# Start-up of a fused attention and feed-forward kernel: another order of the raw weight loads, a second DMA queue for the gate rows, another order of GpSimd's work

## The chip, the cores and the metric

One core of a Trainium2 chip runs the kernel. Five engines work from instruction streams of their own: TensorE (PE; PEld is its weight load), VectorE (DVE), ScalarE (ACT), GpSimd (POOL) and SyncE (SP), which here only issues DMAs. They meet through semaphores. The metric is the device time of one execution in microseconds (us), lower is better.

## The reference

```python
for t in range(S):                                  # q, k, v, o_gate: B=2, H=8, S=768, D=40
    m_new = np.maximum(f_gate[:, :, t] + m, i_gate[:, :, t])
    f_stab = np.exp(f_gate[:, :, t] + m - m_new)
    i_stab = np.exp(i_gate[:, :, t] - m_new)
    C = f_stab[:, :, None, None] * C + i_stab[:, :, None, None] * np.einsum('bhd,bhe->bhde', vt, kt)
    n = f_stab[:, :, None] * n + i_stab[:, :, None] * kt
    h_tilde = np.einsum('bhde,bhe->bhd', C, qt)
    denom = np.maximum(np.abs(np.einsum('bhd,bhd->bh', n, qt)[:, :, None]), 1.0)
    y[:, :, t] = h_tilde / (1.0 + np.exp(-o_gate[:, :, t])) / denom
x = y as (1536 tokens, 320)
x = ((x @ w_a) * (x @ w_b)) @ w_out                 # d_ff = 1536
h = x @ w_in;  out = np.maximum(0.01 * h, h) @ w_out2   # d_ff = 2048
```

A gated linear attention is followed by two feed-forward layers. All is float32.

## The kernel before, in words

The 768 steps are cut into 6 chunks of 128. Chunk 0 of the attention is computed alone, at the head of the program. Then the first layer's work begins: TensorE walks through tiles. A tile is 128 hidden columns (an index j from 0 to 11 in layer one) for a group of one or two chunks of tokens. `project_in(t)` (L1038, 16 matmuls) makes the two products of a tile. ScalarE copies the first one (`copy_product`, L613), VectorE multiplies (L822), ScalarE makes the high part (`hidden_high`, L620), VectorE the low part (L831), and `project_out` (L1062, 8 matmuls for one chunk) runs two tiles later. Between tiles, at places fixed by hand (`START`, `STEP_AT`; tile n has the places 2n and 2n+1), stand the steps of attention for chunks 1 to 5. Chunk 1 starts at place 13, behind tile 6: scores (L907), the state's update (L919), more scores at place 15, then at place 17 the state's part and the weighted sums (L933, L943).

The float32 weights are split in two parts. Raw piece j (576 KB) is loaded into `w_raw` by SP (`load_w1`, L358). ScalarE rounds it to the high part (`w1_high`, L567; piece 0 is done by GpSimd at L507), and GpSimd subtracts to get the low part (`w1_low`, L493). Tile j of the first chunk can't start before piece j's low part is done. In ScalarE's program `w1_high(j)` stands directly behind `copy_product(j - 3)` and ahead of `hidden_high(j - 3)`, so a raw piece that has not landed stops all that ScalarE has to do behind it.

The gates of chunk 0 come as `gate_rows`. Those of the later chunks come twice: by row (`gates_row`, 16 partitions) for the running maximum over all later steps (scan at L771, which raises `pre` to 1), and by chunk (`gates_by_chunk`, 80 partitions). The scan stands in VectorE's program between chunk 0's own gate work and chunk 0's `probs` (L689). Behind `pre` 1, SP sends five pieces of the running maximum (L417); behind `pre` 4 it stores the cumulated gates to memory (`a_scratch`), behind `ea_done` their exponentials (`e_scratch`), and reads both back, broadcast over the partitions, for chunk 1 (`load_a(1)`, `load_e(1)`). ScalarE's `weights` (L534) and GpSimd's `mask` (L469) work on the broadcast. VectorE's `probs` for chunk 1, on which TensorE's second scores wait, need the mask. All of SP's DMAs stand in one program, and a wait of SP holds back all that is behind it.

Of the kernel before, what the change touches and what calls it, by code (L numbers as in the profile page):

```python
# [13 lines left out]
L = P  # L14
# [87 lines left out]
            self.bank = 4 if self.chunks == 1 and self.j % 2 else 1  # L102


def build(nc, gates0_d, gates_d, qk_d, tok_d, o_d, w1_d, w2_d, out_d):
    a_scratch = nc.dram_tensor("a_scratch", (LATER, BH, L), F32, kind="Internal").ap()
    e_scratch = nc.dram_tensor("e_scratch", (LATER, BH, L), F32, kind="Internal").ap()

# [1 line left out]
    with ctx:  # L110
# [211 lines left out]
        def w1_raw(j, width):  # L322
            return w_raw[:, j * W1C + W1H:j * W1C + W1H + width]
# [28 lines left out]
        @block.sync  # L352
        def _(sp):
            def load_qk(c):
                sp.dma_start(qk[:, c % 2], qk_d[c]).then_inc(qk_in[c % 2], 16)

            def load_w1(j):
                sp.dma_start(w1_raw(j, W1H), w1_d[j]).then_inc(raw_in[j], 16)  # L358

            def load_w2(j):  # L360

                if j < EXTRA:
                    sp.wait_ge(xs_ready, x0_parts(NCH))
                    sp.wait_ge(x0_ready, 2 * NCH)
                else:
                    sp.wait_ge(p2_done, TILES1 - NT1 + j - EXTRA + 1)
                if j >= NT1:
                    sp.wait_ge(w_ready, NT1 + j - NT1 + 1)
                sp.dma_start(w2_raw(j), w2_d[j]).then_inc(raw_in[j % NT1], 16)

            def load_a(c):
                if c >= 2:
                    sp.wait_ge(y_ready, 2 * (c - 1))
                sp.dma_start(wexp[:, c % 2], a_scratch[c - 1:c].to_broadcast([P, BH, L])).then_inc(abc_in[c % 2], 16)

            def load_e(c):


                sp.wait_ge(y_ready, 2 * c)
                for b, rows in enumerate((HALF, D)):  # L380
                    sp.dma_start(qdec[half(b, rows)],
                                 e_scratch[c - 1:c, H * b:H * (b + 1)].to_broadcast([rows, H, L])).then_inc(eab_in, 16)

            def load_v(c):
                sp.dma_start(tok[:, BH * D:TOKW], tok_d[c, :, BH * D:TOKW]).then_inc(v_in, 16)

            def load_k(c):
                sp.dma_start(tok[:, 0:BH * D], tok_d[c, :, 0:BH * D]).then_inc(k_in, 16)

            def load_tok(c):  # L390
                sp.wait_ge(y_ready, 2 * c)
                sp.wait_ge(up_ready, c)
                load_v(c)
                load_k(c)

            def load_o(c):
                sp.wait_ge(x0_ready, 2 * c)
                sp.dma_start(ogate[:], o_d[:, c]).then_inc(o_in, 16)

            sp.dma_start(gates0[:], gates0_d).then_inc(gates0_in, 16)  # L400
            sp.dma_start(ogate[:], o_d[:, 0]).then_inc(o_in, 16)
            load_qk(0)
            sp.dma_start(gates_row[0:BH], gates_d.rearrange("g c h t -> h g c t")).then_inc(gates_in, 16)

            sp.wait_ge(gates0_in, 16)
            load_v(0)
            load_w1(0)
            load_w1(1)
            load_w1(2)
            sp.dma_start(gates_ch[0:LBH].rearrange("p (g t) -> p g t", t=L),  # L410
                         gates_d.rearrange("g c h t -> (c h) g t")).then_inc(gates_ch_in, 16)
            load_k(0)
            sp.wait_ge(pre, 1)
            for c in range(LATER):

                first = (c + 1) * L - 1
                sp.dma_start(m_ch[c * BH:(c + 1) * BH, 0:L + 1], m_run[0:BH, first:first + L + 1]).then_inc(m_in, 16)  # L417
            load_w1(3)
            load_qk(1)
            load_w1(4)  # L420
            load_w1(5)
            sp.wait_ge(pre, 4)
            sp.dma_start(a_scratch.rearrange("c h t -> (c h) t"), a_cum[0:LBH]).then_inc(a_out, 16)
            sp.wait_ge(ea_done, 1)
            sp.dma_start(e_scratch.rearrange("c h t -> (c h) t"), ea[0:LBH]).then_inc(e_out, 16)
            sp.wait_ge(a_out, 16)
            load_w1(6)
            load_a(1)
            load_w1(7)
            sp.wait_ge(e_out, 16)  # L430
            load_e(1)
            load_o(1)
            for j in range(8, NT1):
                load_w1(j)
            load_a(2)
            load_tok(1)
            for c in range(2, NCH):

                sp.wait_ge(s_ready, 2 * (c - 1))
                if c > 2:  # L440
                    sp.wait_ge(qdec_ready, c - 2)
                load_qk(c)
                load_e(c)
                load_o(c)
                load_tok(c)
                if c + 1 < NCH:
                    load_a(c + 1)
            for j in range(NT2):
                load_w2(j)
            for g in range(N2):  # L450
                for u in range(2):
                    sp.wait_ge(out_copied[u], 2 * (g + 1))
                    sp.dma_start(out_d[2 * g + u], y_out[:, 2 * u:2 * u + 2]).then_inc(y_stored, 16)
            sp.wait_ge(y_stored, 2 * N2 * 16)

        @block.gpsimd
        def _(pool):
# [33 lines left out]
            def w1_low(j):  # L491
                pool.wait_ge(w_high, j + 1)
                nc.gpsimd.tensor_tensor(w1_part(j, 1, 0, W1L), w1_raw(j, W1L), w1_part(j, 0, 0, W1L).bitcast(F32),  # L493
                                        ALU.subtract).then_inc(w_ready, 1)

            def w2_split(j):
# [9 lines left out]
            pool.wait_ge(raw_in[0], 16)  # L506
            nc.gpsimd.tensor_scalar(w1_part(0, 0, 0, W1H), w1_raw(0, W1H), 1.0, 1.0, ALU.mult,  # L507
                                    ALU.mult).then_inc(w_high, 1)
            for j in range(6):
                w1_low(j)  # L510
            k_decayed(0)
            for j in range(6, 10):
                w1_low(j)
            for c in START:
                for n in range(4):
                    mask(c, n)
                q_decayed(c)
                if c < NCH - 1:
                    state_decayed(c)
                    k_decayed(c)  # L520
                if c == 1:
                    for j in range(10, NT1):
                        w1_low(j)
            for j in range(NT2):
                w2_split(j)

# [1 line left out]
        def _(act):  # L528
# [34 lines left out]
            def w1_high(j):  # L563

                act.wait_ge(w_high, j)
                act.wait_ge(raw_in[j], 16)
                nc.scalar.activation(w1_part(j, 0, 0, W1H), w1_raw(j, W1H), ACT.Identity).then_inc(w_high, 1)  # L567

            act.wait_ge(o_in, 16)
            nc.scalar.activation(ogate[:], ogate[:], ACT.Sigmoid).then_inc(o_done, 1)  # L570
            for k, n in enumerate(QUARTERS0):
# [5 lines left out]
                                 bias=a_cum0[0:BH, L - 1:L]).then_inc(pre0, 1)  # L577
            yt_copy(0, 0)
            yt_copy(0, 1)
            w1_high(1)  # L580
            for b in range(B):
                x0_high(0, slice(b * L, (b + 1) * L), 2 * b)
            w1_high(2)
# [310 lines left out]
        def _(pe):  # L894
# [99 lines left out]
            weighted_sum(0, 1)  # L994
            transpose_y(0, 0)
            transpose_y(0, 1)
            keep_warm(3, ident, ident, 0)
            transpose_x0(0, (0,))
            keep_warm(3, ident, ident, 0)
            transpose_x0(0, (1,))  # L1000
# [153 lines left out]
```

## Time and profile before

| | us |
|---|---|
| median of 3 runs | 442.67 (442.02 to 443.35) |
| the profiled execution's own time | 443.0 |
| its span, first to last instruction | 441.3 |
| TensorE busy | 427.5 |
| VectorE, ScalarE, GpSimd busy | 197.7, 172.6, 105.8 |

TensorE is busy for 97% of the span, at a granted clock of 1.00 in every slice. The profiled execution is 0.33 us above the median of the three runs, and its time is 1.7 us longer than its span.

### The profile page before, as it was taken

The numbers are of one execution on the slowest core, as the hardware profiler recorded it, in microseconds if no ns is written. First come the engines' busy times: TensorE is split into PE (matmuls) and PEld (weight loads), VectorE is DVE, ScalarE is ACT, GpSimd is POOL, SyncE is SP. The second block draws the span as 40 slices with busy tenths as digits, with TensorE's granted clock in tenths as the row PEclk, the third lists the DMA queues.
The fourth block names the chain that finished last, engine by engine and source line by source line (L and its number), as shares of the span: only waits on it lengthen the run. The fifth ranks groups of instructions, "written<-read, shape, count | busy, mean of one in ns | idle before, by whom it ended". The sixth has DMA issues, their size and how long they took to land.

```text
span 441.3 us, 7413 instructions
## 1 busy us (share of the span) xinstructions
PE 427.5 (97%) x2951; PEld 377.7 (86%) x2951; DVE 197.7 (45%) x353; ACT 172.6 (39%) x353; POOL 105.8 (24%) x87
## 2 busy tenths in 40 slices
PE   7887799999999999999999999999999999999997
PEld 5787799999988888888888888999999999999996
DVE  5541575857356445534322226333344333433342
ACT  5655746372473253223322225333333333333332
POOL 1767935050050030039544440000000000000000
PEclk9999999999999999999999999999999999999999
DMA  8969425343132210051221210000010000010001
GB/s 283 316 254 360 168 70 163 131 175 141 38 142 113 68 62 2 1 163 68 62 70 65 66 34 0 1 0 1 1 61 1 1 0 1 3 58 0 1 1 59
DMA packets 11372, 35.36 MB, mean 80 GB/s; under 512 B 1298, under 2 KB 3522, under 8 KB 9930
## 3 DMA queue, kind: packets, MB, share of 16 engines
q1 hardware_dynamic: 11338, 34.90, 22.8%
q8 instruction: 23, 0.38, 0.3%
q14 instruction: 11, 0.09, 0.1%
HBM read 32.80 MB, written 2.05 MB: 79 GB/s over the span
## 4 chain that ended last, share of the span: by engine, by line
PE 85%; DMA 6%; DVE 2%; SPq 2%; ACT 1%; issue 1%; POOL 1%; ACTq 0%; DVEq 0%
PE banks L1038 46%; PE banks L1076 19%; PE banks L1062 14%; DMA w_raw<-w 4%; PE banks L907 2%; PE banks L943 2%; DMA gates_row<-gates 1%; DVE o_gate L706 1%; PE banks L933 1%; PE banks L961 1%; PE banks L919 1%; SPq L417 1%; PE banks L951 1%; POOL w_slots L493 1%; ACT weights L534 0%
## 5 line engine op out<-in xcount | busy, mean ns | idle before, releaser
L1038 PE MATMUL banks<-x_parts,w_slots 128*128 128x512 f32 (+1 forms) x984 | 196.2, 350 | 4.0 <-ACT a_copy L613 3.9
L1038 PEld LDWEIGHTS banks<-x_parts,w_slots 128*128 128x128 f32 x984 | 158.6, 189 | 27.2 <-POOL w_slots L493 2.6
L613 ACT ACTIVATE a_copy<-banks 128x512 f32<-128x512 f32 (+1 forms) x96 | 52.1, 542 | 131.2 <-PE banks L1038 131.0
L620 ACT ACTIVATE hidden_high<-banks 128x512 fp32r<-128x512 f32 (+1 forms) x96 | 52.2, 544 | 102.1 <-DVE banks L822 62.2
L831 DVE TENSOR_TENSOR hidden_low<-banks,hidden_high 128x512 fp32r<-128x512 f32 (+1 forms) x96 | 60.0, 625 | 69.1 <-ACT hidden_high L620 66.8
L824 DVE SCALAR_TENSOR_TENSOR banks<-banks,a_copy 128x512 f32<-128x512 f32 x48 | 33.6, 700 | 69.8 <-ACT a_copy L613 69.8
L1062 PE MATMUL banks<-hidden_high,w_slots 128*128 128x256 f32 (+1 forms) x240 | 64.7, 343 | 0.0
L822 DVE TENSOR_TENSOR banks<-banks,a_copy 128x256 f32<-128x256 f32 (+1 forms) x48 | 27.0, 563 | 82.6 <-PE banks L1038 74.9
L1076 PE MATMUL banks<-w_slots,hidden_high 128*128 128x320 f32 x216 | 47.8, 308 | 0.0
L1062 PE MATMUL banks<-hidden_low,w_slots 128*128 128x256 f32 (+1 forms) x144 | 47.4, 336 | 0.0
L1062 PEld LDWEIGHTS banks<-hidden_high,w_slots 128*128 128x128 f32 x240 | 41.3, 190 | 5.2 <-issue 0.6
L1038 PE MATMUL banks<-x_parts,w_slots_extra 128*128 128x512 f32 x168 | 41.9, 391 | 0.0
L1076 PEld LDWEIGHTS banks<-w_slots,hidden_high 128*128 128x128 f32 x216 | 37.2, 188 | 1.9
L1076 PE MATMUL banks<-w_slots_extra,hidden_high 128*128 128x320 f32 x168 | 37.2, 308 | 0.0
L1038 PEld LDWEIGHTS banks<-x_parts,w_slots_extra 128*128 128x128 f32 x168 | 30.8, 188 | 5.6
L1076 PE MATMUL banks<-w_slots,hidden_low 128*128 128x320 f32 x108 | 33.4, 309 | 0.0
L469 POOL TENSOR_SCALAR_AFFINE_SELECT weights<-weights 128x512 f32<-128x512 f32 x20 | 12.5, 634 | 80.5 <-ACT weights L534 80.5
L493 POOL TENSOR_TENSOR w_slots<-w_raw,w_slots 128x1088 fp32r<-128x1088 f32 x12 | 30.1, 2521 | 5.9 <-ACT w_slots L567 5.7
L1076 PEld LDWEIGHTS banks<-w_slots_extra,hidden_high 128*128 128x128 f32 x168 | 29.0, 188 | 1.6
L1062 PEld LDWEIGHTS banks<-hidden_low,w_slots 128*128 128x128 f32 x144 | 27.3, 189 | 2.9
L1076 PE MATMUL banks<-w_slots_extra,hidden_low 128*128 128x320 f32 x84 | 26.0, 309 | 0.0
L534 ACT ACTIVATE weights<-weights,per_step 128x128 f32<-128x128 f32 x80 | 24.7, 392 | 0.0
(109 smaller groups left out, 336.6 us busy)
## 6 DMA issues: line engine op xcount, KB each, us to landing
w_raw<-w SPq DMA_DIRECT2D x12, 576.0 KB, 9.0
qk_buf<-qk SPq DMA_DIRECT2D x6, 1024.0 KB, 8.0
weights<-a_scratch SPq DMA_DIRECT2D x5, 1024.0 KB, 7.2
w_raw<-w SPq DMA_DIRECT2D x9, 352.0 KB, 2.9
w_raw_extra<-w SPq DMA_DIRECT2D x7, 352.0 KB, 5.7
tok_buf<-tok SPq DMA_DIRECT2D x6, 336.0 KB, 3.6
o_gate<-og SPq DMA_DIRECT2D x6, 320.0 KB, 2.9
tok_buf<-tok SPq DMA_DIRECT2D x6, 320.0 KB, 4.4
```

Of the source, the lines that this page charges most:

```text
L469: nc.gpsimd.affine_select(out=w, in_=w, compare_op=ALU.is_ge, fill=0.0, base=0, pattern=[[0, HU], [1, L]], channel_multiplier=-1).then_inc ...
L493: nc.gpsimd.tensor_tensor(w1_part(j, 1, 0, W1L), w1_raw(j, W1L), w1_part(j, 0, 0, W1L).bitcast(F32), ALU.subtract).then_inc(w_ready, 1)
L534: ins = nc.scalar.activation(wexp[:, c % 2, h], wexp[:, c % 2, h], ACT.Exp, bias=per_step[:, 0, c - 1, h:h + 1])
L613: act.activation(acp[:, 0:t.size], banks[:, t.bank if t.layer else 0, 0:t.size], ACT.Identity).then_inc(copy_done, 1)
L620: act.activation(hh[:, t.n % 3, 0:t.size], banks[:, t.bank, 0:t.size], ACT.Identity).then_inc(high_done, 1)
L822: ins = nc.vector.tensor_tensor(h, h, a, ALU.mult)
L824: ins = nc.vector.scalar_tensor_tensor(out=h, in0=h, scalar=0.01, in1=a, op0=ALU.mult, op1=ALU.max)
L831: nc.vector.tensor_tensor(hl[:, t.n % 3, 0:t.size], banks[:, t.bank, 0:t.size], hh[:, t.n % 3, 0:t.size].bitcast(F32), ALU.subtract).then_ ...
L907: ins = nc.tensor.matmul(banks[:, s_bank(c, j, b), x * L:(x + 1) * L], qk[rows, c % 2, 0, h], qk[rows, c % 2, 1, h], start=True, stop=True)
L1038: ins = nc.tensor.matmul(banks[:, bank, 0:t.size], w, xs[:, xi, t.cols], start=(n == 0), stop=(n == len(terms) - 1))
L1062: ins = nc.tensor.matmul(out_tile(t, kc), lhs, rhs[:, 0:t.size], start=(clears and n == 0), stop=(t.last and n == len(pairs) - 1), skip_gr ...
L1076: ins = nc.tensor.matmul(banks[:, OUT[i], 0:DM], h[:, i * P:(i + 1) * P], w[part][:, KC * P:W2C], start=(t.j == 0 and n == 0), stop=(t.las ...
```

## The change

SP waits for `o_in` (chunk 0's output gate) instead of `gates0_in` ahead of the first weights. Raw pieces 3 to 6 are loaded in a row behind the running maximum's pieces, ahead of `load_qk(1)` and of the wait for `pre` 4; later pieces move up by one place. The later gates are laid out in memory on the host, so that each partition reads one run (5120 bytes by row, 1024 bytes by chunk) instead of runs of 512 bytes, and the load by row is issued by ScalarE's queue at the start of its program. GpSimd makes the high part of piece 1, which ScalarE did before. The masks, `q_decayed` and `state_decayed` of chunk 1 move ahead of the last low parts. One warming matmul goes.

```diff
-            sp.dma_start(gates_row[0:BH], gates_d.rearrange("g c h t -> h g c t")).then_inc(gates_in, 16)
-
-            sp.wait_ge(gates0_in, 16)
+
+            sp.wait_ge(o_in, 16)
             load_v(0)
             load_w1(0)
             load_w1(1)
             load_w1(2)
-            sp.dma_start(gates_ch[0:LBH].rearrange("p (g t) -> p g t", t=L),
-                         gates_d.rearrange("g c h t -> (c h) g t")).then_inc(gates_ch_in, 16)
+            sp.dma_start(gates_ch[0:LBH], gates_ch_d).then_inc(gates_ch_in, 16)
             load_k(0)
             sp.wait_ge(pre, 1)
...
-            load_w1(3)
+            for j in range(3, 7):
+                load_w1(j)
             load_qk(1)
-            load_w1(4)
-            load_w1(5)
             sp.wait_ge(pre, 4)
             sp.dma_start(a_scratch.rearrange("c h t -> (c h) t"), a_cum[0:LBH]).then_inc(a_out, 16)
+            load_w1(7)
             sp.wait_ge(ea_done, 1)
             sp.dma_start(e_scratch.rearrange("c h t -> (c h) t"), ea[0:LBH]).then_inc(e_out, 16)
             sp.wait_ge(a_out, 16)
-            load_w1(6)
             load_a(1)
-            load_w1(7)
+            load_w1(8)
...
-            for j in range(6):
+            w1_low(0)
+            pool.wait_ge(raw_in[1], 16)
+            nc.gpsimd.tensor_scalar(w1_part(1, 0, 0, W1H), w1_raw(1, W1H), 1.0, 1.0, ALU.mult,
+                                    ALU.mult).then_inc(w_high, 1)
+            for j in range(1, 7):
                 w1_low(j)
             k_decayed(0)
-            for j in range(6, 10):
+            w1_low(7)
+
+            mask(1, 0)
+            mask(1, 1)
+            w1_low(8)
+            mask(1, 2)
+            mask(1, 3)
+            q_decayed(1)
+            state_decayed(1)
+            for j in range(9, NT1):
                 w1_low(j)
-            for c in START:
+            k_decayed(1)
+            for c in range(2, NCH):
...
+            act.dma_start(gates_row[0:BH], gates_row_d).then_inc(gates_in, 16)
             act.wait_ge(o_in, 16)
...
-            w1_high(1)
...
-            keep_warm(3, ident, ident, 0)
+            keep_warm(2, ident, ident, 0)
```

On SP's program, from the pieces of the running maximum to the loads behind chunk 1's gates, this stands before (w_raw is a raw weight piece, weights the broadcast for chunk 1 or 2):

```order
9 L417 DMA m_by_chunk<-m_run 16x129 x5
10 L358 DMA w_raw<-w1 128x1152
11 L355 DMA qk_buf<-qk 128x2048
12 L358 DMA w_raw<-w1 128x1152 x2
13 L423 DMA a_scratch<-a_cum 80x128
14 L425 DMA e_scratch<-ea 80x128
15 L358 DMA w_raw<-w1 128x1152
16 L374 DMA weights<-a_scratch 128x2048
17 L358 DMA w_raw<-w1 128x1152
```

and this after, in the same place of the program:

```order
8 L415 DMA m_by_chunk<-m_run 16x129 x5
9 L358 DMA w_raw<-w1 128x1152 x4
10 L355 DMA qk_buf<-qk 128x2048
11 L420 DMA a_scratch<-a_cum 80x128
12 L358 DMA w_raw<-w1 128x1152
13 L423 DMA e_scratch<-ea 80x128
14 L374 DMA weights<-a_scratch 128x2048
15 L358 DMA w_raw<-w1 128x1152
```

Before `a_scratch` three pieces (3, 4, 5) were issued, now four (3 to 6); piece 7 has moved from behind `load_a(1)` to between the two stores, and piece 8 stands where piece 7 stood.

On GpSimd, from the first raw piece to the end of chunk 1's work (L507 is a high part, L493 low parts, L469 masks, L476 `k_decayed`, L482 `q_decayed`, L487 `state_decayed`), this stands before:

```order
11 L507 TENSOR_SCALAR w_slots<-w_raw 128x1152
12 L493 TENSOR_TENSOR w_slots<-w_raw,w_slots 128x1088 x6
13 L476 TENSOR_TENSOR tok_buf<-tok_buf,per_step 128x640
14 L493 TENSOR_TENSOR w_slots<-w_raw,w_slots 128x1088 x4
15 L469 AFFINE_SELECT weights<-weights 128x512 x4
16 L482 TENSOR_TENSOR q_decayed<-qk_buf,q_decayed 104x1024
17 L487 TENSOR_TENSOR state_dec<-state,ea_state 104x336
18 L476 TENSOR_TENSOR tok_buf<-tok_buf,per_step 128x640
19 L493 TENSOR_TENSOR w_slots<-w_raw,w_slots 128x1088 x2
```

and this after, where the lines are 3 lower up to L490:

```order
11 L504 TENSOR_SCALAR w_slots<-w_raw 128x1152
12 L490 TENSOR_TENSOR w_slots<-w_raw,w_slots 128x1088
13 L508 TENSOR_SCALAR w_slots<-w_raw 128x1152
14 L490 TENSOR_TENSOR w_slots<-w_raw,w_slots 128x1088 x6
15 L473 TENSOR_TENSOR tok_buf<-tok_buf,per_step 128x640
16 L490 TENSOR_TENSOR w_slots<-w_raw,w_slots 128x1088
17 L466 AFFINE_SELECT weights<-weights 128x512 x2
18 L490 TENSOR_TENSOR w_slots<-w_raw,w_slots 128x1088
19 L466 AFFINE_SELECT weights<-weights 128x512 x2
20 L479 TENSOR_TENSOR q_decayed<-qk_buf,q_decayed 104x1024
21 L484 TENSOR_TENSOR state_dec<-state,ea_state 104x336
22 L490 TENSOR_TENSOR w_slots<-w_raw,w_slots 128x1088 x3
```

Ten low parts stood ahead of the first mask of chunk 1, now eight do, and one more stands between the second and the third mask.

At the head of ScalarE's program, up to the first tile's copy, this stands after (before, there was no DMA in it, and one more L567 stood ahead of the first x_parts row):

```order
1 L577 DMA gates_row<-gates_by_row 16x1280
2 L579 ACT_TABLE_LOAD
3 L579 ACTIVATE o_gate<-o_gate 128x640
4 L583 ACT_TABLE_LOAD
5 L583 ACTIVATE weights<-banks 128x512 x4
6 L585 ACTIVATE w_state_row<-w_row,a_cum 16x128
7 L560 ACTIVATE y_transposed<-banks 106x512 x2
8 L567 ACTIVATE x_parts<-banks 128x2x128
9 L569 ACTIVATE x_parts<-banks 64x128
10 L567 ACTIVATE x_parts<-banks 128x2x128
11 L569 ACTIVATE x_parts<-banks 64x128
12 L575 ACTIVATE w_slots<-w_raw 128x1152
```

The first weight piece that ScalarE rounds is now piece 2, behind chunk 0's output.

## Rows read from the trace of the kernel before

**Rows 1.** The page's first part: TensorE's busy time, share of the span, instructions

```profile
PE 427.5 (97%) x2951; PEld 377.7 (86%) x2951; DVE 197.7 (45%) x353; ACT 172.6 (39%) x353; POOL 105.8 (24%) x87
```

**Rows 2.** Windows: us, busy (x) of PE, PEld, DVE, ACT, POOL, clock, DMA share, GB/s

```profile
0.00:18.07 18.07, 13.89 (x125) 10.74 (x125) 10.80 (x33) 8.84 (x16) 7.22 (x11) 1.00 0.84 282
18.07:56.24 38.17, 31.93 (x334) 30.06 (x334) 15.71 (x39) 24.32 (x54) 30.41 (x17) 1.00 0.72 266
56.24:441.30 385.06, 381.72 (x2496) 336.87 (x2494) 171.18 (x283) 139.41 (x285) 68.12 (x60) 1.00 0.16 52
```

**Rows 3.** Waits of TensorE: in total us, times, longest

```profile
PE banks L1038 <- ACT a_copy L613: 3.9, 4, 1.2
PE banks L907 <- DVE weights L689: 2.4, 1, 2.4
```

**Rows 4.** Timeline of TensorE: start us, us, what, idle before and its releaser

```profile
18.07 6.07 PE L1038 MATMUL banks<-x_parts,w_slots 128*128 128x256 f32 x48
...
24.82 0.28 PE L1062 MATMUL banks<-hidden_low,w_slots 128*128 128x256 f32 x1
25.71 2.15 PE L1038 MATMUL banks<-x_parts,w_slots 128*128 128x256 f32 x16 [0.61 <-ACT a_copy L613]
...
49.18 1.16 PE L907 MATMUL banks<-qk_buf 64*128 64x128 f32 x16 [2.38 <-DVE weights L689]
```

**Rows 5.** Groups from 18 to 56.3 us: ScalarE's roundings, busy, mean, idle before

```profile
L567 ACT ACTIVATE w_slots<-w_raw 128x1152 fp32r<-128x1152 f32 x10 | 11.6, 1162 | 8.6 <-DMA w_raw<-w 8.6
```

**Rows 6.** Timeline of ScalarE: pieces 7 and 8, then eight exponentials

```profile
35.67 1.16 ACT L567 ACTIVATE w_slots<-w_raw 128x1152 fp32r<-128x1152 f32 x1 [2.48 <-DMA w_raw<-w]
...
39.52 1.17 ACT L567 ACTIVATE w_slots<-w_raw 128x1152 fp32r<-128x1152 f32 x1 [2.14 <-DMA w_raw<-w]
...
44.77 2.44 ACT L534 ACTIVATE weights<-weights,per_step 128x128 f32<-128x128 f32 x8
```

**Rows 7.** Timeline of SP's issues: a_scratch, piece 6, load_a(1)

```profile
22.72 0.34 SPq L423 DMA_DIRECT2D a_scratch<-a_cum  x1
...
25.69 0.43 SPq L358 DMA_DIRECT2D w_raw<-w  x1
26.16 0.43 SPq L374 DMA_DIRECT2D weights<-a_scratch  x1
```

**Rows 8.** Windows of 2 us, columns as in rows 2

```profile
4.00:6.00 2.00, 1.95 (x16) 1.32 (x18) 1.56 (x5) 1.59 (x2) 0.00 (x0) 1.00 1.00 406
6.00:8.00 2.00, 1.09 (x12) 0.20 (x4) 0.00 (x0) 1.32 (x3) 0.00 (x0) 1.00 1.00 235
...
24.00:26.00 2.00, 1.39 (x12) 1.21 (x11) 0.83 (x3) 2.00 (x5) 1.45 (x2) 1.00 0.03 9
```

**Rows 9.** Timeline of GpSimd: a low part, chunk 1's masks, then q_decayed

```profile
44.69 2.53 POOL L493 TENSOR_TENSOR w_slots<-w_raw,w_slots 128x1088 fp32r<-128x1088 f32 x1 [1.42 <-ACT w_slots L567]
47.17 2.39 POOL L469 TENSOR_SCALAR_AFFINE_SELECT weights<-weights 128x512 f32<-128x512 f32 x4
49.53 2.40 POOL L482 TENSOR_TENSOR q_decayed<-qk_buf,q_decayed 104x1024 f32<-104x1024 f32 x1
```

**Rows 10.** Timelines of DVE and TensorE around chunk 0's scores

```profile
8.51 1.54 DVE L771 TENSOR_TENSOR_SCAN m_run<-gates_row,m_run 16x640 f32<-16x640 f32 x1 [2.88 <-DMA gates_row<-gates]
9.98 2.45 DVE L689 TENSOR_TENSOR weights<-banks,weights 128x512 f32<-128x512 f32 x4
...
8.01 2.06 PE L907 MATMUL banks<-qk_buf 64*128 64x128 f32 x32 [0.93 <-DMA qk_buf<-qk]
11.37 2.27 PE L943 MATMUL banks<-weights,tok_buf 128*42 128x128 f32 x32 [1.31 <-DVE weights L689]
```

**Rows 11.** DMA issues one by one: KB, us from issue to landing

```profile
gate_rows<-gates SPq DMA_DIRECT2D x1, 128.0 KB, 2.1
...
gates_row<-gates SPq DMA_DIRECT2D x1, 80.0 KB, 6.3
...
tok_buf<-tok SPq DMA_DIRECT2D x1, 320.0 KB, 9.4
...
a_scratch<-a_cum SPq DMA_DIRECT2D x1, 40.0 KB, 2.5
```

More of the change, by code:

```diff
@@ L102, in __init__, with build @@
             self.bank = 4 if self.chunks == 1 and self.j % 2 else 1
-def build(nc, gates0_d, gates_d, qk_d, tok_d, o_d, w1_d, w2_d, out_d):
+def build(nc, gates0_d, gates_row_d, gates_ch_d, qk_d, tok_d, o_d, w1_d, w2_d, out_d):
     a_scratch = nc.dram_tensor("a_scratch", (LATER, BH, L), F32, kind="Internal").ap()
@@ L432, in _ @@
             load_o(1)
-            for j in range(8, NT1):
+            for j in range(9, NT1):
                 load_w1(j)
@@ L508, in _ @@
                                     ALU.mult).then_inc(w_high, 1)
-            for j in range(6):
+            w1_low(0)
[3 more added lines that the diff above has]
+            for j in range(1, 7):
                 w1_low(j)
             k_decayed(0)
-            for j in range(6, 10):
+            w1_low(7)
[6 more added lines that the diff above has]
+            state_decayed(1)
+            for j in range(9, NT1):
                 w1_low(j)
-            for c in START:
+            k_decayed(1)
+            for c in range(2, NCH):
                 for n in range(4):
@@ L520, in _ @@
                     k_decayed(c)
-                if c == 1:
-                    for j in range(10, NT1):
-                        w1_low(j)
             for j in range(NT2):
@@ L1121 @@
     gates0 = np.tile(gates[:, 0].transpose(1, 0, 2).reshape(BH, 2 * L), (P // BH, 1))
+    gates_row = gates[:, 1:].transpose(2, 0, 1, 3).reshape(BH, 2 * LATER * L)
+    gates_ch = gates[:, 1:].transpose(1, 2, 0, 3).reshape(LBH, 2 * L)
     qk = np.stack([x.reshape(B, H, NCH, L, D).transpose(2, 0, 4, 1, 3) for x in (k, q)], axis=3)
@@ L1144 @@
     arrays, aps = {}, []
-    for name, a in (("gates0", gates0), ("gates", gates[:, 1:]), ("qk", qk), ("tok", tok), ("og", og), ("w1", w1),
-                    ("w2", w2)):
+    for name, a in (("gates0", gates0), ("gates_by_row", gates_row), ("gates_per_chunk", gates_ch), ("qk", qk),
+                    ("tok", tok), ("og", og), ("w1", w1), ("w2", w2)):
         arrays[name] = np.ascontiguousarray(a)
```

## The prediction

> **What bounds the kernel now.** I read the busy times first. TensorE is busy for 427.5 of 441.3 us [rows 1], so whatever the change gives must come out of the 13.8 us in which it is not. The busy times by stretch then say where these lie [rows 2]: 4.2 us before the first tile of layer one (18.07 less 13.89), 6.2 us from there to 56.24 us, where tile 9 starts (38.17 less 31.93), and 3.3 us in all the rest, about as much as the last outputs' copies and stores take. The granted clock is 1.00 throughout. So the question is only what the first 56 us become; what is won there moves everything behind it forward, because TensorE is then the bound without a break.
>
> The waits of TensorE name two releasers in that stretch [rows 3]: four waits of a project_in for ScalarE's copy, 3.9 us in all (tiles 3, 5, 6 and 7), and one of 2.4 of chunk 1's second scores for VectorE. Together with rounding, the 6.24 of above. The ends of matmuls are modelled: the last one before a gap is given 0.28 us, while 48 of them in a row take 6.07, 0.126 each [rows 4]. So each of the five gaps is really about 0.14 longer than the record has it, and the loss is 6.24 + 5 x 0.14 = 6.9 us.
>
> Why is the copy late? ScalarE's group of roundings (w1_high) sat 8.6 us idle for raw pieces that had not landed [rows 5], in four waits, the last two 2.48 and 2.14 us for pieces 7 and 8 [rows 6]. The hidden_high and the next copy, for which TensorE waits, stand behind that in its program. Why are the pieces late? SP issued piece 6 only at 25.69, behind its waits for the gates [rows 7], and meanwhile the 16 DMA engines had almost nothing to do: share 0.03 from 24 to 26 us [rows 8]. The gap of 2.4 has another cause. The masks of chunk 1 started at 47.17, right behind a low part that had itself waited 1.42 and then ran 2.53 [rows 9]. That one low part in front is as much as the gap.
>
> **The change, part by part.** I write T0 for the start of the first tile, 18.07 now.
>
> *The gate rows.* They took 6.3 us to land [rows 11]; VectorE waited 2.88 for them up to 8.51, and the scan behind them (1.54) held back probs, which ran from 9.98. The first weighted sum needs two of the four probs (2.45 / 4 = 0.6 each) and started at 11.37 [rows 10]. Issued first in ScalarE's program, about 1 us, they should be there before VectorE has finished chunk 0's own gate work at 5.6 (8.51 less 2.88): the first load on SP's queue took 2.1 us [rows 11]. The scan then ends at 7.2. Bounds: if qk(0) still lands at 8.0, the scores end at 10.07 and the second probs at 10.7, which is 0.6 us won. If qk(0) lands by 7.1, where TensorE began to wait (8.01 less 0.93), the scores end at 9.15, the second probs at 9.9, and 1.4 us are won. The engines moved 406 GB/s in the 2 us before 6.0, and only 235 at a share of 1.00 in the next two [rows 8], when the gate rows' 160 pieces of 512 bytes were due; these pieces go, and the weights are issued 1.5 us later, behind the landing of the 320 KB output gate. Both leave the engines to qk(0). I take 1.2 us, nearer the upper end. From the weighted sum to T0 it is one chain of copies, transposes and VectorE work, so T0 becomes 16.9.
>
> *First weights.* Their later issue and one more high part on GpSimd (as many elements as ScalarE's rounding, 1.16 [rows 6]) must not delay tile 1. With raw piece 0 at 10.7, where GpSimd took it up in the trace, 1.2 + 2.5 + 1.2 + 2.5 gives 18.1 for the low part of piece 1, against T0 + 2.0 = 18.9. Cost 0 under that cover; if piece 0 came 1.5 us later, TensorE would lose 0.7. The next low part follows ScalarE's rounding of piece 2 at T0: T0 + 3.7, wanted at T0 + 4.0. The warming matmul stood in a stretch in which TensorE waits for VectorE's x0: 0, and at most 0.1 gained.
>
> *Raw pieces.* TensorE's pace without gaps: 2.0 per project_in (16 x 0.126), 1.0 per project_out, 0.6 for the turned gates. So tile 5 starts at T0 + 6.1 + 1.0 + 2.0 + 0.6 + 1.0 + 2.0 + 1.0 = T0 + 13.6; its first product is done 1.0 later, the copy 0.4 behind that, and ScalarE wants piece 8 at T0 + 15 = 31.9. In the same way it wants piece 7 at T0 + 12 and piece 4 at T0 + 3.7. With `pre` at 1 by 7.2, SP sends the running maximum's five pieces as soon as it has issued k(0), and pieces 3 to 6 from about 10.4. All bytes up to and with qk(1) are 7.4 MB; at 400 GB/s from 2.2 us on they have landed by 22, pieces 4 and 6 by 17 and 20. Both waits go. Piece 7 is issued right behind a_scratch, at 21.5 (22.72 less 1.2), and lands by 25; its wait goes. Piece 8 now stands directly behind load_a(1), as piece 7 did, which landed at 35.7 [rows 6]. load_a(1) needs a_scratch written (2.5 us [rows 11]), so it is issued at 24.4 instead of 26.16, 1.8 earlier, and one piece less (0.59 MB, 1.4 us) is in front of it: 32.5. ScalarE would wait 0.6 there, but it has slack: behind it come hidden_high (0.4), eight exponentials (2.44) and the copy of tile 6, wanted when tile 7 is due. That is T0 + 13.6 + 2 x 3.0 + 1.9 (chunk 1's first scores and the update) = T0 + 21.4 = 38.3, so 33.7 is early enough. If piece 8 gains nothing and lands at 35.7, the copy is done at 35.7 + 1.2 + 0.4 + 2.4 + 0.4 = 40.1, a loss of 2 us. The four gaps give 3.9 + 4 x 0.14 = 4.4 us, 2.4 at that bound.
>
> *GpSimd's order.* Chunk 1's first two masks now follow low part 7. If ScalarE takes piece 8 at T0 + 15.6, their exponentials end at T0 + 19.6 and the masks 0.6 later. The copy of tile 6, the next rounding, hidden_high and VectorE's low part end at T0 + 21.9, two probs at T0 + 23.1, and the second scores are due at T0 + 24.4: no wait, 2.38 + 0.14 = 2.5 us won. If mask or probs came 2.5 us later than this, half of it would be lost. What is late next? Low part 8 sits behind the masks: T0 + 20.2 + 2.5 = T0 + 22.7, wanted by tile 8 at T0 + 25.5. The other masks, q_decayed (2.4) and state_decayed (0.8) end at T0 + 27.6, wanted at T0 + 28.5; low part 9 at T0 + 30.1, wanted by tile 9 at T0 + 31.3 (38.17 less 6.9). It fits, with about 1 us in hand. k_decayed(1), now behind three low parts, ends at T0 + 36.4, wanted by the update in tile 12, T0 + 43.
>
> Sum: 6.9 for the gaps (T0 to tile 9) and 1.2 for the head, 8.1 us. Against the profiled execution's 443.0 this is 434.9; that execution was 0.33 above the median of the three, so 434.6.
>
> **The rivals.**
> *A, as forecast*: both parts, 434.6, itself from 433.4 to 435.3.
> *B, the gate rows bring nothing at the head*: they share the 16 engines with qk(0), which are full from 4 to 8 us [rows 8], and land near 8.5 again. Then only the gaps count: 442.7 - 6.9 = 435.8, or 436.4 if pieces 3 to 6 stay late too. Against it: they are issued before the bulk, not behind it. The Trainium skill, page "DMA: Bandwidth & Descriptors", section "Issuing engines are not separate DMA queues", says that DMAs of all engines run on the same 16 engines and interleave, so that a second issuing engine saves only the time of the issue; by that rule alone B holds. The trace can't decide it, since it has one issuing queue.
> *C, something is still late*: piece 8, or GpSimd's low parts with their 1 us in hand, cost 1 to 4 us of the 8.1: 435.6 to 438.6. For it speaks that piece 8's slack of 1.2 us rests on a landing 3.2 us earlier than its predecessor's.
> *D, the waits merely move*: the DMA total is the bound and tile 9 starts as late as before, within 1.3 us of 442.7. Against it stands the idle stretch of the engines at 24 to 26.
> *E, slower*: ScalarE's queue is served last. The scan stands ahead of probs in VectorE's program, so each microsecond that the gate rows land behind 8.5 moves T0, and `pre` 1 with it. If they landed only behind the first backlog, at 14.7 (k(0), 9.4 us behind its issue at 5.3 [rows 11]), T0 would lose 6.2, pieces 3 to 6 would be issued at 19 and the gaps would not close: 445 to 448. It decides from a landing at about 14 us on. No row suggests one.
>
> **How the numbers follow.** Chances: A 0.48, B 0.20, C 0.20, D 0.06, E 0.06. The range of 433.4 to 438.8 holds A, B and nearly all of C. A measurement can tell 0.3%, 1.3 us, from no change: A, B and C are faster than 441.3, D the same, E slower.
>
> **What would show it.** Gate rows landed before 5.6 us and the first weighted sum near 10; the first tile near 17; no idle time of ScalarE ahead of a rounding beyond about 0.6 at piece 8; the DMA share above 0.9 from 24 to 26 us; no gap of TensorE at the second scores; tile 9 at 48 to 49. What would make it wrong: a late qk(0), piece 1's low part behind tile 1, or a mask that still waits behind a low part.

## The result

| | before | changed |
|---|---|---|
| median, us | 443.01 (442.02 to 444.56, 4 runs) | 436.71 (436.31 to 438.45, 4 runs) |
| ratio of the times, 95% interval | | 0.9862 (0.9823 to 0.9902) |
| profiled execution, own time and span | 443.0, 441.3 | 436.31, 434.6 |

The change makes the kernel 1.4% faster, and a ratio of 1 lies outside the interval. The forecast was 434.6 with a range of 433.4 to 438.8: the time lies in the range, 2.1 us above the point. The profiled execution of the changed kernel is the fastest of its four runs, 0.40 us below their median.

The busy times of the changed kernel in the three stretches that answer to [rows 2], cut again at the start of the first tile and of tile 9:

```profile
0.00:18.42 18.42, 14.83 (x123) 11.27 (x123) 10.91 (x33) 7.79 (x14) 8.24 (x12) 1.00 0.91 328
18.42:49.55 31.13, 31.13 (x334) 29.90 (x334) 15.81 (x39) 24.37 (x54) 28.09 (x17) 1.00 0.80 295
49.55:434.60 385.05, 381.72 (x2496) 336.83 (x2494) 171.30 (x283) 139.51 (x285) 70.55 (x61) 1.00 0.16 52
```

The middle stretch holds the same 334 matmuls and has shrunk from 38.17 to 31.13 us, all of it busy: 7.04 us won. The last one is the same to 0.01. The first one is 0.35 us longer. Together -6.69, the difference of the spans (441.3 and 434.6).

TensorE's timeline, against [rows 4], has no wait left between the tiles, nor at chunk 1's second scores (L1046 is project_in, L915 the scores):

```profile
18.42 6.08 PE L1046 MATMUL banks<-x_parts,w_slots 128*128 128x256 f32 x48
...
25.29 2.08 PE L1046 MATMUL banks<-x_parts,w_slots 128*128 128x256 f32 x16
...
39.43 2.17 PE L1046 MATMUL banks<-x_parts,w_slots 128*128 128x256 f32 x16
...
42.49 1.16 PE L915 MATMUL banks<-qk_buf 64*128 64x128 f32 x16
...
49.55 2.18 PE L1046 MATMUL banks<-x_parts,w_slots 128*128 128x256 f32 x16
```

Of ScalarE's waits for raw pieces, 8.6 us in [rows 5], one is left, for piece 8, and it ends early enough to be covered. GpSimd's first masks stand before low part 8, against [rows 9]:

```profile
34.42 1.17 ACT L575 ACTIVATE w_slots<-w_raw 128x1152 fp32r<-128x1152 f32 x1 [1.13 <-DMA w_raw<-w]
```

```profile
37.09 0.64 POOL L466 TENSOR_SCALAR_AFFINE_SELECT weights<-weights 128x512 f32<-128x512 f32 x1 [1.17 <-ACT weights L542]
38.26 0.63 POOL L466 TENSOR_SCALAR_AFFINE_SELECT weights<-weights 128x512 f32<-128x512 f32 x1 [0.53 <-ACT weights L542]
38.86 2.54 POOL L490 TENSOR_TENSOR w_slots<-w_raw,w_slots 128x1088 fp32r<-128x1088 f32 x1
```

The head went the other way. Its DMA issues one by one (KB, us to landing), and the timelines of VectorE and TensorE, against [rows 10, 11]:

```profile
gate_rows<-gates SPq DMA_DIRECT2D x1, 128.0 KB, 3.1
gates_row<-gates_by_row ACTq DMA_DIRECT2D x1, 80.0 KB, 3.0
...
qk_buf<-qk SPq DMA_DIRECT2D x1, 1024.0 KB, 7.0
```

```profile
3.97 0.42 DVE L760 TENSOR_TENSOR_SCAN m_run<-gate_rows 128x128 f32<-128x128 f32 x1 [1.01 <-DMA gate_rows<-gates]
...
6.53 1.53 DVE L779 TENSOR_TENSOR_SCAN m_run<-gates_row,m_run 16x640 f32<-16x640 f32 x1
9.99 0.69 DVE L697 TENSOR_TENSOR weights<-banks,weights 128x512 f32<-128x512 f32 x1 [1.93 <-PE banks L915]
10.89 1.89 DVE L697 TENSOR_TENSOR weights<-banks,weights 128x512 f32<-128x512 f32 x3 [0.20 <-PE banks L915]
```

```profile
8.71 2.06 PE L915 MATMUL banks<-qk_buf 64*128 64x128 f32 x32 [0.21 <-DMA qk_buf<-qk]
11.72 2.27 PE L951 MATMUL banks<-weights,tok_buf 128*42 128x128 f32 x32 [0.95 <-DVE weights L697]
```

The later gates' rows landed at 3.8, as forecast, and their scan was over at 8.1 instead of 10.05. But chunk 0's own gate rows, issued at 0.80 in both kernels, took 3.1 us instead of 2.1, and qk(0) took 7.0 instead of 6.3. VectorE waited 1.01 us, TensorE's chunk 0 work began later, and VectorE, free early, now waited for the scores. The 0.35 us by itself is no firm figure: in the five profiles with the head of the kernel before, the first tile starts between 17.81 and 18.41 (18.07 in [rows 4], and four in the table below). The later landing of the gate rows is firm, 3.1 us in both profiles of the full change and 2.0 to 2.4 in the twelve others.

### The profile page after: what moved, and what is told of

It reads as the page before. It is cut to its first block, busy times and chain, and to the rows that moved or that the text cites. A ratio compares the mean times of both kernels' runs of the same rounds, so it can differ in the third digit from the quotient of the medians.

```text
span 434.6 us, 7408 instructions
## 1 busy us (share of the span) xinstructions
PE 427.7 (98%) x2949; PEld 378.0 (87%) x2949; DVE 198.0 (46%) x353; ACT 171.7 (40%) x352; POOL 106.9 (25%) x88
## 4 chain that ended last, share of the span: by engine, by line
PE 93%; DVE 3%; DMA 2%; issue 1%; ACT 1%; SPq 0%; DVEq 0%
PE banks L1046 50%; PE banks L1084 19%; PE banks L1070 15%; PE banks L915 3%; PE banks L951 2%; DMA qk_buf<-qk 2%; DVE o_gate L714 1%; PE banks L941 1%; PE banks L969 1%; PE banks L927 1%; PE banks L959 1%; DVE x L736 0%; DVE banks L730 0%; ACT hidden_high L628 0%; DVE banks L830 0%
## 5 line engine op out<-in xcount | busy, mean ns | idle before, releaser
L1046 PE MATMUL banks<-x_parts,w_slots 128*128 128x512 f32 (+1 forms) x984 | 196.0, 350 | 0.1
L1046 PEld LDWEIGHTS banks<-x_parts,w_slots 128*128 128x128 f32 x984 | 158.7, 189 | 22.8 <-issue 0.4
L1046 PE MATMUL banks<-x_parts,w_slots_extra 128*128 128x512 f32 x168 | 41.9, 391 | 0.0
L1046 PEld LDWEIGHTS banks<-x_parts,w_slots_extra 128*128 128x128 f32 x168 | 30.8, 188 | 5.6
L490 POOL TENSOR_TENSOR w_slots<-w_raw,w_slots 128x1088 fp32r<-128x1088 f32 x12 | 30.1, 2530 | 1.3 <-ACT w_slots L575 1.1
L1070 PEld LDWEIGHTS banks<-hidden_low,w_slots 128*128 128x128 f32 x144 | 27.3, 189 | 2.9
```

Of the source, the lines that this page charges most:

```text
L1046: ins = nc.tensor.matmul(banks[:, bank, 0:t.size], w, xs[:, xi, t.cols], start=(n == 0), stop=(n == len(terms) - 1))
L1070: ins = nc.tensor.matmul(out_tile(t, kc), lhs, rhs[:, 0:t.size], start=(clears and n == 0), stop=(t.last and n == len(pairs) - 1), skip_gr ...
```

## The experiments

Each kernel was timed in five rounds beside the kernel before, four kernels to a chip. There were six runs of each, twelve of GpSimd's order alone. The ratios are to the kernel before, whose median was 444.69, 443.87 and 443.70 us in the three groups (four, four and four rows of the table). "First tile" and "piece 8" are from each kernel's one profiled execution, whose own time stands in the column "profiled"; piece 8 is the moment at which ScalarE took it up and, in brackets, how long it had waited for the landing. The full change ran only in the first group. The intervals of the seven kernels from "later rows by SP behind qk(0)" to "and piece 1 by ScalarE" all overlap that of the full change, so their times do not tell them from it, and what is said of them is read from one execution each.

| kernel | median (lowest to highest) | ratio (95%) | profiled | first tile | piece 8 |
|---|---|---|---|---|---|
| raw order alone | 439.75 (437.28 to 440.78) | 0.9887 (0.9839 to 0.9936) | 440.39 | 17.99 | 35.41 (2.54) |
| GpSimd's order alone | 440.43 (437.80 to 442.65) | 0.9917 (0.9881 to 0.9953) | 438.33 | 17.81 | 37.23 (1.97) |
| raw and GpSimd order | 436.06 (435.70 to 436.79) | 0.9818 (0.9775 to 0.9861) | 435.97 | 18.08 | no wait |
| the full change again | 437.02 (436.62 to 437.60) | 0.9840 (0.9794 to 0.9887) | 436.62 | 18.72 | no wait |
| later rows by SP behind qk(0) | 438.01 (436.03 to 440.40) | 0.9870 (0.9821 to 0.9919) | 440.40 | 17.99 | 37.90 (5.04) |
| ScalarE's load behind chunk 0's gates | 436.58 (435.57 to 439.23) | 0.9846 (0.9801 to 0.9891) | 436.71 | 18.30 | 35.56 (2.33) |
| the same, SP waits for gates0_in | 437.06 (436.16 to 439.61) | 0.9857 (0.9813 to 0.9902) | 436.91 | 18.97 | 35.82 (1.98) |
| later rows by SP, SP waits for gates0_in | 437.37 (435.83 to 438.33) | 0.9851 (0.9809 to 0.9894) | 437.24 | 17.91 | 36.09 (3.31) |
| later rows as SP's second load | 436.46 (435.24 to 437.17) | 0.9845 (0.9813 to 0.9876) | 437.17 | 17.63 | 36.08 (3.58) |
| and pieces 3, 4 ahead of `pre` 1 | 436.20 (435.72 to 436.47) | 0.9839 (0.9809 to 0.9869) | 436.05 | 17.99 | 34.71 (1.68) |
| and piece 1 by ScalarE | 435.85 (435.06 to 436.57) | 0.9832 (0.9798 to 0.9866) | 435.79 | 17.90 | no wait |
| raw and GpSimd order, once more | 437.15 (436.38 to 440.23) | 0.9879 (0.9840 to 0.9918) | 440.23 | 18.41 | 37.71 (4.43) |

**The parts alone.** First the raw pieces' new order, on the kernel before.

```diff
-            load_w1(3)
+            for j in range(3, 7):
+                load_w1(j)
             load_qk(1)
-            load_w1(4)
-            load_w1(5)
...
+            load_w1(7)
...
-            load_w1(6)
             load_a(1)
-            load_w1(7)
+            load_w1(8)
...
```

> Kernel before with SP's new order of the raw pieces alone. Theory (the gaps add up): the four gaps ahead of project_in (3.86 us recorded, 4.4 real) close, the gap at chunk 1's second scores stays at about 2.4 us because low part 9 still stands ahead of the masks; tile 9 starts at about 51.8 instead of 56.24, ratio 0.990. Rival (one bound): the raw pieces are all of it, the mask comes early too once ScalarE is early; the whole 6.9 us, tile 9 at 49.3, ratio 0.984.

The waits of TensorE behind 18 us in it (total, times, longest) show that the theory's pattern holds: the four waits for ScalarE's copy are down to one, the one for the masks is as before.

```profile
PE banks L906 <- DVE weights L688: 2.4, 1, 2.4
PE banks L1037 <- ACT a_copy L612: 0.5, 1, 0.5
```

But tile 9 started at 53.62, not at 51.8. Half a microsecond is the wait that is left, because piece 8 landed at 35.4. The rest is TensorE's clock: the granted clock (third column from the end) fell behind the gap of 2.4 us.

```profile
38.00:42.00 4.00, 3.49 (x58) 3.28 (x57) 0.86 (x2) 4.00 (x13) 2.58 (x2) 1.00 1.02 420
42.00:46.00 4.00, 1.61 (x14) 1.40 (x14) 2.04 (x4) 2.62 (x7) 4.00 (x6) 0.88 1.00 408
46.00:50.00 4.00, 4.00 (x31) 3.78 (x29) 1.77 (x4) 2.64 (x5) 4.00 (x4) 0.70 0.14 59
```

That is 4 x 0.12 + 4 x 0.30 = 1.7 us of full clock lost, a part of it while the engine stood idle anyway. The ratio of 0.989 fits the theory's 0.990; the rival's 0.984 is just inside the interval too, but the wait that stayed speaks against it. The theory had no loss of clock in it, and the kernel before loses clock in many of its runs too (last section). Runs of equal clock, 0.999 or above, give the same: 437.28 and 437.41 against a median of 441.89, a ratio of 0.990.

Then GpSimd's order alone, on the kernel before.

```diff
...
+            w1_low(7)
+
+            mask(1, 0)
+            mask(1, 1)
+            w1_low(8)
+            mask(1, 2)
+            mask(1, 3)
+            q_decayed(1)
+            state_decayed(1)
+            for j in range(9, NT1):
                 w1_low(j)
...
```

> Kernel before with GpSimd's new order alone (piece 1's high part stays with ScalarE). Theory: the gap at the second scores (2.38 recorded, 2.5 real) closes, the four others stay; tile 9 at about 53.7, ratio 0.994. Rival: with the raw pieces late, ScalarE's exponentials and low part 9, now behind q_decayed, are the bound: less than 1 us gained, tile 9 above 55.2, ratio above 0.998.

The wait of the scores was gone, and two of the four waits for the copy, 1.9 us together, were seen. Tile 9 started at 51.49, earlier than 53.7, since this execution had its pieces earlier than the one shown of before: ScalarE took up piece 8 at 37.23, not at 39.52. It is also one of the faster of the twelve (438.33, where the median is 440.43). The ratio of 0.992 is nearer the theory's 0.994 than the rival's 0.998, which its interval leaves out.

Both together, on the kernel before:

> Kernel before with SP's new raw order and GpSimd's new order, and nothing of the head (gate rows, wait, piece 1, warming matmul). Theory: all five gaps close, 6.9 us, first tile at 18.07, tile 9 at 49.2, and it is 0.3 us faster than the full change, whose head cost 0.35 us in its trace. Rival: the head's edits carry part of the gain, because without an early start of the running maximum pieces 3 to 6 come 2 us later and piece 4 still makes ScalarE wait: tile 9 at 50 or later, slower than the full change by 1 us or more.

The full change again, on the same chip:

> The full change again, on the same chip as the three parts. Theory (its head is not faster): first tile at 18.4 again, gate rows of chunk 0 landed 3.1 us after their issue, tile 9 at 49.5, ratio 0.985. Rival (the late landing of chunk 0's gate rows was chance of one execution): they land after 2.1 us as before, first tile near 17.4, tile 9 near 48.5.

All gaps closed in both. The first tile of the two orders alone was at 18.08 and tile 9 at 49.22, 31.14 us apart, as in the full change. The full change had its first tile at 18.72 and chunk 0's gates landed after 3.1 us a second time, so that landing is no chance. Its median was 0.96 us above that of the two orders, whose six times all lie below 436.8. The head's rival fell with that: in this group none of the gain needed its edits. The late piece 4 did not show either: with pieces 3 to 6 issued from 13.2, not 11.3, ScalarE waited for none of them.

**Which edit makes the head late.** The load goes back to SP, behind qk(0), with its long runs:

```diff
             load_qk(0)
+            sp.dma_start(gates_row[0:BH], gates_row_d).then_inc(gates_in, 16)
...
-            act.dma_start(gates_row[0:BH], gates_row_d).then_inc(gates_in, 16)
```

> Full change, but the later gates' rows (long runs kept) are issued by SP behind qk(0) again. Theory (the second queue's load, issued at the same instant as chunk 0's gate rows, holds those back by 1.0 us): they land 2.1 us after their issue again, VectorE's first scan starts at 3.0 instead of 3.97, the first tile at 17.7 to 18.1. Rival (SP's longer wait for the output gate is what makes qk(0) late): chunk 0's gates are early, but qk(0) still lands 7.0 us or more after its issue (8.7 us), and the first tile stays at 18.4 or later.

VectorE's first scan started at 2.99 and the first tile came at 17.99, qk(0) after 6.2 us: the second queue's load, issued in the same instant, had held back the gate rows. SP's longer wait had not. For qk(0) the profiles split in the same way: it took 6.8 to 7.3 us in the four kernels in which ScalarE's queue issued the rows, and 5.4 to 6.6 in the ten with SP's queue alone. But the time did not get better (438.01). The rows landed after 6.2 us as in the kernel before, so the scan ended at 10.0, pieces 3 to 6 were issued from 13.18, and piece 8 came at 37.9. In TensorE's timeline the price is one gap ahead of tile 7, and a clock that halves behind it (this execution, 440.40, is the slowest of the six):

```profile
42.08 2.92 PE L1046 MATMUL banks<-x_parts,w_slots 128*128 128x256 f32 x16 [3.01 <-ACT a_copy L621]
```

```profile
42.00:44.00 2.00, 1.92 (x13) 1.95 (x14) 1.11 (x3) 2.00 (x5) 2.00 (x2) 0.78 1.01 406
44.00:46.00 2.00, 2.00 (x11) 2.00 (x11) 1.43 (x4) 2.00 (x8) 1.80 (x3) 0.50 1.05 434
46.00:48.00 2.00, 2.00 (x22) 1.68 (x21) 0.87 (x3) 1.97 (x4) 2.00 (x2) 0.87 0.41 166
```

So the early rows seem to pay not at the head but by letting the DMA stream start earlier; how far that is shown is taken up below. Next, ScalarE's queue is kept and its load waits:

```diff
+            act.wait_ge(gates0_in, 16)
             act.dma_start(gates_row[0:BH], gates_row_d).then_inc(gates_in, 16)
```

> Full change, but ScalarE issues its load only when chunk 0's gate rows have landed. Theory of the second queue: chunk 0's gates land after 2.1 us, the later rows by 6 to 7 us, the first tile between 17.2 and 17.8, 0.6 to 1.2 us faster than the full change. Rival (SP's wait): qk(0) lands at 8.7 or later, scores start there, first tile at 18.1 to 18.4, 0 to 0.3 us faster.

Chunk 0's gates were there after 2.1 us again. But the rows, issued at 2.9 and now behind qk(0) in time, took 5.8 us:

```profile
gates_row<-gates_by_row ACTq DMA_DIRECT2D x1, 80.0 KB, 5.8
```

On SP's queue, behind the same load, it was 6.0 to 6.6. Here the second queue did not pass the bulk. The theory had the rows at 6 to 7 and the first tile at 17.2 to 17.8; it was 18.30. In these runs what counted was the moment of the issue, not the queue: issued at 0.80, ahead of the bulk, the rows were there after 3.0 us. The traces agree with what the Trainium skill says on the page "DMA: Bandwidth & Descriptors", section "Issuing engines are not separate DMA queues": DMAs of all issuing engines run on the same 16 DMA engines and interleave, and a second one saves only the time of the issue.

The same with SP's old wait:

> As the run before it, and SP waits for gates0_in again instead of o_in. Theory of the second queue: nothing more is gained by it, or 0.3 us is lost, since the weights then share the engines with qk(0). Rival (SP's wait): qk(0) lands at 8.0 instead of 8.7 and the first tile comes another 0.5 to 0.7 us earlier.

The first tile came at 18.97, 0.7 later: with the weights issued at 3.4 the rows took 6.4 us and qk(0) 6.9. In these two profiles SP's longer wait is worth having; in the pair with the rows on SP's queue (17.99 with it, 17.91 without) it is not. So the wait is not shown to matter. And SP's queue with SP's old wait:

> The later gates' rows by SP (long runs), and SP waits for gates0_in: of the head's edits only the long runs, GpSimd's share of piece 1 and the warming matmul remain. Both theories: first tile within 0.2 us of the 18.08 of raw and GpSimd order alone, time 436.0 to 436.3 where that one had 436.06. If the long runs matter, the rows land before 8.5 and the first tile is up to 0.5 us earlier.

First tile 17.91 and rows after 6.1: with runs of 512 bytes, too, they landed after 6.0 to 6.6 us in five profiles, so no gain of the long runs by themselves is shown. The median of 437.37 was above the forecast; in the profiled execution (437.24) piece 8 came at 36.1 and left a gap of 1.28 us.

**Another place.** The rows by SP, as its second load, ahead of the bulk:

```diff
             sp.dma_start(gates0[:], gates0_d).then_inc(gates0_in, 16)
+            sp.dma_start(gates_row[0:BH], gates_row_d).then_inc(gates_in, 16)
             sp.dma_start(ogate[:], o_d[:, 0]).then_inc(o_in, 16)
...
-            act.dma_start(gates_row[0:BH], gates_row_d).then_inc(gates_in, 16)
```

> Full change, but the later gates' rows (long runs) are issued by SP as its second load, right behind chunk 0's gate rows and ahead of the output gate and qk(0). Theory (what counts is the place ahead of the bulk, not the queue): chunk 0's gates land 2.1 us after their issue, the later rows within 3 us of theirs, the scan is over by 7.3, the first tile at 17.6 to 18.1, pieces 3 to 6 are issued from about 10.5, piece 8 has landed by 34.5; 436.0 with little spread. Rival (only a second queue passes the bulk): the rows land near 8 again, pieces 3 to 6 are issued at 13, piece 8 makes ScalarE wait 2 us or more, 437 to 438 with a spread of 3 us.

The first two loads landed 2.3 us after their issues, and the first tile came at 17.63, the earliest of all (the two kernels that follow have the same first loads, and 17.99 and 17.90):

```profile
gate_rows<-gates SPq DMA_DIRECT2D x1, 128.0 KB, 2.3
gates_row<-gates_by_row SPq DMA_DIRECT2D x1, 80.0 KB, 2.3
```

The rival fell: these rows needed no second queue. But the theory's piece 8, landed by 34.5, did not come true either. Pieces 3 to 6 were issued from 11.84, since SP had waited for the output gate until 5.4, and piece 8 came at 36.08 in the profiled execution and left a gap of 1.54 us. Two pieces ahead of the wait for `pre` 1:

```diff
             load_k(0)
+            load_w1(3)
+            load_w1(4)
             sp.wait_ge(pre, 1)
...
-            for j in range(3, 7):
+            for j in range(5, 7):
```

> As the run before it, and raw pieces 3 and 4 are issued ahead of the wait for pre 1. Theory (the start of the DMA stream sets when piece 8 lands): share above 0.95 from 12 to 18 us, piece 8 another 1 us earlier, ScalarE never waits for a piece; 435.8 and the smallest spread. Rival (the landing of piece 8 is set by load_a(1) and what is issued behind 24 us): no change of piece 8, same time as the run before it within 0.3 us.

DMA share was 1.01 to 1.04 from 12 to 18 us and piece 8 came 1.4 us earlier, though ScalarE still waited 1.68 us for it, and the six times lie within 0.8 us, the smallest spread of the twelve. The median moved by 0.26 us, which the spread does not tell from nothing, and which is what the rival said. One execution of each can't decide between the two: in the full change piece 8 moved by 2.7 us from one profile to the next (34.4 and 31.7). Last, piece 1 back to ScalarE (`w1_high(1)` in its old place):

> As the run before it, and piece 1's high part is made by ScalarE again. Theory: GpSimd's share of piece 1 was covered (its low parts had 1 us in hand), no difference within 0.2 us. Rival: the 1.16 us on GpSimd are what makes the full change slower than raw and GpSimd order alone; 0.5 us or more faster than the run before it.

0.35 us faster, with ranges that overlap; neither theory's number is shown. This is the best median of all, 435.85, and its interval overlaps that of the full change. The two orders alone, once more:

> Raw and GpSimd order alone, once more, beside the others. Theory (its good time of 436.06 came of its earlier first tile, and its piece 8 can be as late as in the kernels whose rows come by SP behind qk(0)): first tile at 18.1, median 436 to 437 and single times above 437. Rival (it has an advantage of its own): all times below 436.8 as the first time.

This time two of six times were at 440. The profiled execution is one of them: piece 8 came at 37.7, one gap opened ahead of tile 7, and the clock fell behind it:

```profile
41.89 3.66 PE L1044 MATMUL banks<-x_parts,w_slots 128*128 128x256 f32 x16 [2.39 <-ACT a_copy L619]
```

```profile
40.00:44.00 4.00, 2.11 (x10) 2.15 (x11) 1.34 (x3) 4.00 (x13) 3.10 (x3) 0.74 1.00 390
44.00:48.00 4.00, 4.00 (x36) 3.75 (x36) 2.28 (x6) 3.97 (x10) 3.79 (x4) 0.83 0.51 206
```

The same kernel had no wait at piece 8 in its other profile. Its first good median was partly luck. The ten times of the full change lie between 436.31 and 438.45, the twelve of the two orders alone between 435.70 and 440.23; the full change did not run beside them the second time.

## Why the prediction was right, and where it was wrong

- *The five gaps, 6.9 us*: right. 7.04 us, and 31.14 in the two orders alone. That each recorded gap hides about 0.14 us more behind the modelled end of a matmul was needed for that: the recorded 6.24 would have been 0.8 too small.
- *Their split*: right in kind. The raw order alone left the 2.4 us at the scores, GpSimd's order alone removed it. That the parts add up to 4.4 and 2.5 is not shown to the microsecond, as executions of one kernel differ by more.
- *The raw pieces*: pieces 4, 6 and 7 without a wait, as forecast. Piece 8 was taken up at 34.42 instead of 32.5, between the forecast and its bound of 35.7. With T0 at 18.42 the slack reached to 35.2, so it cost nothing in this execution. The experiments bear this slack out: it lets piece 8 be T0 + 16.8 (33.7 less 16.9), and in the six profiles of the new raw order with a gap ahead of tile 7 the gap, with 0.14 added, is what piece 8 came later than that, to 0.05 us (3.15 us where it was taken up at 37.90 and T0 was 17.99). The share from 24 to 26 us was 0.74, not above 0.9, and from 22 to 24 it was 0.16: the pieces up to qk(1) had landed by about 22, as forecast, but SP's wait for `pre` 4 moved with the first tile, from the forecast 21.5 to 23.07. Since `a_scratch` then landed after 1.5 us and not 2.5, `load_a(1)` went out at 24.59, as forecast. The missing 1.9 us lie in the last step: one piece less in front of piece 8 was to save 1.4 us of the 9.0 that piece 7 had needed from its issue in the kernel before. It was 9.4 us here and 6.4 in the second profile, so the size of that term is open.
- *First weights, piece 1, warming matmul at nothing*: borne out, tile 1 did not wait. The high part of piece 1 took 1.16 us on GpSimd and its low part ended at 18.5.
- *The gate rows, 1.2 us won at the head*: wrong, and in sign: the first tile came 0.35 us later, 0.65 in the second profile. The step that failed is the one that said of the moved loads that "both leave the engines to qk(0)" and put no price on the rows beside chunk 0's own. The rows did come by 3.8, and the scan did leave VectorE's way. But chunk 0's gate rows landed 1.0 us later and qk(0) 0.7 later, and these two, not the scan, then set the start of the scores. The choice of 1.2 between the bounds of 0.6 and 1.4 was too high as well: in the three kernels whose rows come second on SP's queue nothing is held back, and yet the first tile is only 0.1 to 0.4 us earlier than 18.07: TensorE starts the scores at 7.9 to 8.3, as before (8.01), and the weighted sum 3.0 us behind that instead of 3.4. Rival B (435.8) came nearest, by half of its reason: rows and qk(0) do share the engines, but its rows were to land late, and they landed early and delayed the others. The error of 1.55 us here less the 0.14 too little at the gaps is the 1.4 us by which the profiled execution (436.31) missed 434.9. The other 0.7 of the 2.1 us is how the two profiled executions lie to their medians, 0.33 above and 0.40 below.
- *What the early rows do instead*: with them late and the raw pieces in the new order, pieces 3 to 6 are issued 2 us later, and ScalarE took up piece 8 at 35.4 to 37.9 in six of seven profiles, which cost up to 3.0 us plus clock in single executions. With them early it was in time, or at 34.4 and 34.7, in four of five profiles, and at 36.1 in the fifth. The prediction had this only in rival C, as a mishap of the pieces. The first half of a chain is shown. With late rows the DMA engines are still full when SP stores `a_scratch`: a share of 0.90 to 1.06 from 22 to 24 us, `a_scratch` landed after 2.1 to 4.2 us, and `load_a(1)`, with piece 8 right behind it, was issued at 24.9 to 27.3. With early rows it was 0.14 to 0.59, 1.5 to 2.2 us, and 24.1 to 24.9. First the two orders alone, then the full change:

```profile
22.00:24.00 2.00, 2.00 (x19) 2.00 (x19) 1.51 (x5) 1.73 (x5) 2.00 (x1) 1.00 0.90 366
22.00:24.00 2.00, 2.00 (x19) 2.00 (x19) 1.48 (x6) 1.73 (x5) 2.00 (x2) 1.00 0.16 64
```

  The second half is not: from its issue to its landing piece 8 took 7.6 to 11.4 us in the one set of profiles and 6.4 to 11.6 in the other, and nothing tried explains that. The run times speak for the early rows all the same. Of the 36 runs with both orders and late rows six lay above 438.5 us, the same six whose mean granted clock was below 0.999; of the 28 with early rows none did, though twelve of these also have pieces 3 and 4 ahead of `pre` 1, and the groups ran on different chips.
- *The size, luck*: the 6.9 us are the gaps of one execution of the kernel before, at full clock. In the first group its eight runs at full clock have a median of 441.89, which is only 4.9 us above the full change's 437.02; the nine others, at 445.1, are 8.1 above. The forecast had no term for the clock, and it took the gaps of an execution of 443.0 us as those of all. So the gain of the medians (6.3 and 7.7 us) is made of fewer gaps and, as far as these groups show, of some clock, and that it came near 6.9 is in part luck.
- *The range*: A's own range, 433.4 to 435.3, was missed by 1.4 us. The time lies in the whole range because rivals B and C were in it.

## What to carry to other kernels

Small loads on which a chain waits belong ahead of the bulk in time; on another queue, issued in the same instant as the most urgent load, they are early at that one's cost (1.0 us here), and issued behind the bulk they are as late as on the first queue. To cost the start-up of a kernel, follow two chains: the one to the first full tile, and the one that lets the next loads be issued. Judge a start-up by the spread of the runs as well as by the median: a wait that just fits in one execution is a gap in another.

## What the runs showed of the hardware

TensorE's clock can add to such gaps. In the first group's 17 runs of the kernel before, the nine whose mean granted clock was 0.995 or 0.996 had a median of 445.1 us, the eight at 0.999 or 1.000 one of 441.89. Three profiles of other kernels show what such a fall looks like: behind gaps of 2.4 (two kernels) and 3.0 us the granted clock fell to 0.50 for about 3 us, that is from the 2.4 to the 1.2 GHz level; behind the gap of 2.38 us in [rows 4] and one of 1.54 us it stayed at 1.00. That the nine runs lost their clock behind the same gaps is likely, but not shown, as the one profile of this kernel is at 1.00. All ten runs of the full change were at 0.999 or above. So closing the gaps also takes away a loss that the profile of the kernel before did not show, and the shown gain of 1.4 to 1.6% is measured against executions of both kinds.

Landing times of one and the same program moved by microseconds. In the full change, piece 8 landed 9.4 us behind its issue in one profile and 6.4 in the other, with its issue moved by 0.3 us. In the two orders alone it was issued at 25.27 and landed after 7.6 us, in time. The other time `a_scratch`, which `load_a(1)` waits for, took 3.2 us instead of 2.1, and piece 8 was issued at 26.67 and landed after 11.0. What makes the difference was not tried and stays open.
